# Host-transposed keys and queries, stacked score products and a first MLP block of 256 tokens

**Trace summary.** How to read it: one execution, slowest core, us unless ns; L and a number is a source line. 1 busy time by engine, 2 the same in 40 slices (tenths; PEclk the granted TensorE clock), 3 DMA queues, 4 the chain that set the end, 5 groups by cost and what they waited for, 6 DMA issues and landing times.

```text
span 666.6 us, 9696 instructions
## 1 busy us (share of the span) xinstructions
PE 636.8 (96%) x3128; PEld 518.4 (78%) x3128; DVE 439.9 (66%) x1012; ACT 366.4 (55%) x793; POOL 481.1 (72%) x646
## 2 busy tenths in 40 slices
PE   3777999999999999999999999999999999999996
PEld 2666778888788888887888888888888888888885
DVE  4888555555565555554322229988888888888885
ACT  2677444444465455443322227766676666776664
POOL 3898986778777777776776677777766677777652
PEclk9999999999999999999999999999999999999999
DMA  6536841120202020000333330000010000000001
GB/s 142 128 95 153 258 142 34 32 64 0 64 1 64 0 64 1 1 1 5 115 103 93 99 96 0 1 0 1 1 63 2 0 1 1 33 31 1 0 2 63
DMA packets 71865, 32.68 MB, mean 49 GB/s; under 512 B 49792, under 2 KB 66176, under 8 KB 71808
## 3 DMA queue, kind: packets, MB, share of 16 engines
q1 hardware_dynamic: 71808, 32.00, 17.2%
HBM read 28.84 MB, written 3.15 MB: 48 GB/s over the span
## 4 chain that ended last, share of the span: by engine, by line
PE 87%; POOL 7%; DVE 2%; issue 2%; ACT 1%; DMA 1%; DVEq 0%; SPq 0%; POOLq 0%
PE ps L546 39%; PE ps L515 39%; PE ps L460 3%; POOL arena L374 2%; PE ps L470 2%; POOL v_lo L339 2%; PE ps L481 1%; PE ps L482 1%; PE ps L483 1%; POOL v_hi L337 1%; POOL kq L382 1%; POOL arena L388 1%; DMA counts<-in_n_local_dram 1%; PE ps L446 0%; PE ps L447 0%
## 5 line engine op out<-in xcount | busy, mean ns | idle before, releaser
L515 PE MATMUL ps<-xT_hi,wi_hi 128*128 128x512 f32 x384 | 152.8, 398 | 1.2 <-issue 0.9
L515 PE MATMUL ps<-xT_hi,wi_lo 128*128 128x512 f32 x384 | 150.2, 391 | 0.0
L515 PE MATMUL ps<-xT_lo,wi_hi 128*128 128x512 f32 x384 | 149.7, 390 | 0.0
L355 POOL TENSOR_TENSOR wi_lo<-w_raw,wi_hi 128x512 fp32r<-128x512 f32 x96 | 124.4, 1296 | 8.0
L365 POOL TENSOR_TENSOR wo_lo<-w_raw,wo_hi 128x512 fp32r<-128x512 f32 x96 | 124.2, 1294 | 8.0
L350 POOL TENSOR_SCALAR wi_hi<-w_raw 128x512 fp32r<-128x512 f32 x96 | 59.3, 618 | 51.4 <-PE ps L515 51.4
L363 POOL TENSOR_SCALAR wo_hi<-w_raw 128x512 fp32r<-128x512 f32 x96 | 59.8, 623 | 46.4 <-PE ps L546 46.4
L928 DVE TENSOR_TENSOR g_lo<-ps,g_hi 128x512 fp32r<-128x512 f32 x96 | 65.9, 687 | 32.9 <-ACT g_hi L730 32.6
L730 ACT ACTIVATE g_hi<-ps 128x512 fp32r<-128x512 f32 x96 | 57.8, 602 | 51.9 <-DVE ps L922 44.1
L515 PEld LDWEIGHTS ps<-xT_hi,wi_hi 128*128 128x128 f32 x384 | 72.2, 188 | 14.8 <-issue 1.6
L515 PEld LDWEIGHTS ps<-xT_lo,wi_hi 128*128 128x128 f32 x384 | 72.2, 188 | 14.3
(11 more groups left out here) (77 smaller groups left out, 1213.2 us busy)
## 6 DMA issues: line engine op xcount, KB each, us to landing
w_raw<-in_moe_w_in_dram SPq DMA_DIRECT2D x32, 256.0 KB, 3.1
w_raw<-in_moe_w_out_dram SPq DMA_DIRECT2D x32, 256.0 KB, 3.7
arena<-in_q_dram SPq DMA_DIRECT2D x12, 256.0 KB, 2.9
arena<-in_k_dram SPq DMA_DIRECT2D x12, 256.0 KB, 3.6
arena<-in_v_dram SPq DMA_DIRECT2D x12, 256.0 KB, 3.7
out_dram<-arena SPq DMA_DIRECT2D x12, 256.0 KB, 2.1
arena<-in_v_dram SPq DMA_DIRECT2D x10, 192.0 KB, 3.1
arena<-in_v_dram SPq DMA_DIRECT2D x10, 64.0 KB, 1.9
```

Of the source, the lines that this page charges most:

```text
L355: pool.tensor_tensor(wi_lo[:, n % 2], w_raw[:, n % NF, 0:512], wi_hi[:, n % 2].bitcast(F32), ALU.subtract).then_inc(wi_lo_done, 1)
L515: mm = pe.matmul(dst, ws[:, n % 2, w], xs[:, kd, tok], start=i == 0, stop=i == 3 * KD - 1)
```

**Starting point.**

| what | value |
|---|---|
| time, median of 3 runs | 667.03 us (666.86 to 667.11) |
| profiled execution, its span | 666.6 us |
| TensorE matmul busy | 636.8 us (96%) |
| TensorE weight load busy | 518.4 us (78%) |
| VectorE busy | 439.9 us (66%) |
| ScalarE busy | 366.4 us (55%) |
| GpSimd busy | 481.1 us (72%) |
| moved by DMA | 32.7 MB, 71,865 packets |
| chain that ended last | TensorE 87%, GpSimd 7% |

**Computes.**

```python
B, H, S, D = 2, 8, 768, 64
pos = np.arange(S)
rel = pos[:, None] - pos[None, :]
is_global = pos[None, :] < 8
is_local = (rel >= 0) & (rel < 96)
scores = q @ k.transpose(0, 1, 3, 2) / np.sqrt(D) + bias      # bias: -slope of the head * distance
a = softmax(where(is_global | is_local, scores, -1e9))
x = (a @ v).transpose(0, 2, 1, 3).reshape(1536, 512)
h = x @ moe_w_in                        # 512 x 2048
x = np.maximum(0.01 * h, h) @ moe_w_out # 2048 x 512
h = x @ moe2_w_in
g = (a0 + a1*h + a2*h**2 + a3*h**3) / (1 + |b0|*|h| + |b1|*h**2 + 1e-6)
out = g @ moe2_w_out
```

**Patch.** The host lays keys and queries out transposed (head dimension on the partitions, each head's 64 rows twice, one above the other), values as rows of 512, and both weight tiles of a step side by side. One DMA brings a pair's keys and queries, one a tile's values, one a step's weights. Key and query tiles are split straight from the transfer. The low part of a query lies under its high part, so a head's scores are two matmuls with 128 rows in place of three with 64. Batches take turns tile by tile; the two last key tiles and value tiles of each batch stay in place, and GpSimd copies only the global keys and values. The first MLP now has blocks of 256, 512, 512 and 256 tokens, the second three of 512. Eight pairs run ahead of the first step (both first tiles, whose windows are 128 keys wide), and 40 within steps 0 to 39. In the first 16 steps ScalarE makes the weights' high parts. Weights have a ring of six places and are loaded anew for each block.

The sizes and blocks:

```diff
+WRING = 6
+QKRING = 4
+QRING = 3
+NF = 16
+
+BLOCKS = ((0, 0, 256), (0, 256, 512), (0, 768, 512), (0, 1280, 256),
+          (1, 0, 512), (1, 512, 512), (1, 1024, 512))
+    STEPS1 = sum(NF for mlp, _, _ in BLOCKS if mlp == 0)
+    STEPS = len(BLOCKS) * NF
+    BLOCKS1 = STEPS1 // NF
+    FIRST = BLOCKS[0][2] // P * KD
+    OVER = PAIRS - FIRST
+    ACT_WEIGHTS = NF
+    ACT_KEYS = FIRST + 2
```

The transfers:

```diff
+            def load_pair(j):
+                b_, t, hp = pair(j)
+                if j >= QKRING:
+                    sp.wait_ge(qk_lo_done, 2 * (j - QKRING + 1))
+                sp.dma_start(qk_in[:, j % QKRING].rearrange("p a c -> p (a c)"), qk_tiles[b_, t, hp]
+                             ).then_inc(qk_in_s[j % QKRING], 16)
...
+            def load_weights(n):
+                if n >= WRING:
+                    sp.wait_ge(wo_lo_done, n - WRING + 1)
+                sp.dma_start(w_raw[:, n % WRING], w_steps[block_of(n)[0], n % NF]).then_inc(w_in_s[n % WRING], 16)
...
+            def step(n, attend):
+                if attend and n == 0:
+                    load_values(3)
+                if attend and FIRST + n + 4 < PAIRS:
+                    load_pair(FIRST + n + 4)
+                if attend and n % KD == 0 and 4 <= n // KD + 3 < NT:
+                    load_values(n // KD + 3)
+                if WRING <= n + 3 < STEPS:
+                    load_weights(n + 3)
+                if ends_block(n) and n - LAG > STEPS1:
+                    store((n - LAG - STEPS1) // NF - 1)
...
+            for n in range(3):
+                load_weights(n)
...
+                for j in range(4, FIRST + 4):
+                    load_pair(j)
+                sp.wait_ge(table_done, 3 * H)
+                for n in range(3, WRING):
+                    load_weights(n)
+                for n in range(OVER):
+                    step(n, True)
```

GpSimd: the copies of global values and keys, and a step:

```diff
+            def move_values(i):
+                if keeps_globals(i):
+                    b_, t = tile_of(i)
+                    src, dst = (values[0:NGLOB, b_, s].rearrange("p a c -> p (a c)") for s in ((t + 1) % 2, t % 2))
+                    pool.wait_ge(o_ready, KD * (i + 1))
+                    pool.tensor_scalar(dst, src.bitcast(F32), 1.0, 1.0, ALU.mult, ALU.mult).then_inc(v_moved, 1)
+
+            def move_keys(j):
+                if keeps_globals(j // KD):
+                    b_, t, hp = pair(j)
+                    src, dst = (keys[:, b_, hp].rearrange("p a h c -> p (a h) c")[:, :, s * P:s * P + NGLOB]
+                                for s in ((t + 1) % 2, t % 2))
+                    pool.wait_ge(s_ready, 2 * j + 2)
+                    pool.tensor_scalar(dst, src.bitcast(F32), 1.0, 1.0, ALU.mult, ALU.mult).then_inc(k_moved, 1)
...
+                if n + 1 < STEPS:
+                    if n + 1 >= ACT_WEIGHTS:
+                        high_w_in(n + 1)
+                    low_w_in(n + 1)
+                if 0 <= n - 1 < STEPS:
+                    if n - 1 >= ACT_WEIGHTS:
+                        high_w_out(n - 1)
+                    low_w_out(n - 1)
+                if attend and j % KD == 0 and j // KD - 1 >= 2:
+                    move_values(j // KD - 1)
+                if attend and j % KD == 2 and j // KD + 1 < NT:
+                    split_values(j // KD + 1)
+                if attend and j + 1 < PAIRS:
+                    move_keys(j + 1)
+                    scale_p(j + 1)
```

TensorE: the scores, a step, and what runs ahead of the steps:

```diff
             def scores(j):
...
-                    dst = ps[:, bank_set(j) + h, c * P:W]
-                    for i, (q_part, k_part) in enumerate(((0, 0), (0, 1), (1, 0))):
-                        keys = kq[r, hp, k_part, c:2].rearrange("p a b -> p (a b)")
-                        mm = pe.matmul(dst, kq[r, hp, q_part, 2], keys, start=i == 0, stop=i == 2)
+                    dst = ps[:, s_bank(j), h * W:h * W + width(j)]
+                    query = queries[:, j % QRING, h * P:(h + 1) * P]
+                    for part in range(2):
+                        mm = pe.matmul(dst, query, keys[:, b_, hp, part, h, 0:width(j)],
+                                       start=part == 0, stop=part == 1)
                     mm.then_inc(s_ready, 1)
...
+                if attend and j + 1 < PAIRS:
+                    scores(j + 1)
+                if attend and j < PAIRS:
+                    transpose_p(j)
+                if n < STEPS - 1:
                     product_in(n)
-                    return
-                if last_pair:
-                    product_in(n, 0, SPLIT)
-                    weighted_values(j - 1)
-                    product_in(n, SPLIT)
-                elif n < 2 * STEPS - 1:
...
+                if attend and j < PAIRS:
+                    weighted_values(j)
                 if n >= LAG:
-                    product_out(n - LAG, 0)
-                    product_out(n - LAG, 1)
+                    product_out(n - LAG)
...
+                for s in range(FIRST + 2):
+                    if s <= FIRST:
+                        scores(s)
+                    if 0 <= s - 1 < FIRST:
+                        transpose_p(s - 1)
+                    if 0 <= s - 2 < FIRST:
+                        weighted_values(s - 2)
+                for n in range(OVER):
                     step(n, True)
```

ScalarE: the high parts of keys and queries (first ten pairs), and a step:

```diff
+            def high_qk(j):
+                b_, t, hp = pair(j)
+                act.wait_ge(qk_in_s[j % QKRING], 16 * (j // QKRING + 1))
+                act.activation(keys[:, b_, hp, 0, :, t % 2 * P:t % 2 * P + P],
+                               qk_in[:, j % QKRING, 0].rearrange("p (h c) -> p h c", h=2), ACT.Copy
+                               ).then_inc(qk_hi_done, 1)
+                if j >= QRING:
+                    act.wait_ge(s_ready, 2 * (j - QRING) + 2)
+                act.activation(queries[:, j % QRING], qk_in[:, j % QKRING, 1], ACT.Copy).then_inc(qk_hi_done, 1)
...
+                if n + 1 < ACT_WEIGHTS:
+                    high_w_in(n + 1)
+                if 0 <= n - 1 < ACT_WEIGHTS:
+                    high_w_out(n - 1)
+                if attend and j < PAIRS:
+                    split_p(j)
...
+                if attend and j + 1 < PAIRS:
+                    exps(j + 1)
+                if n < STEPS1:
+                    hidden1(n)
...
+                if attend and j < PAIRS:
+                    split_x(j)
...
+                if n < STEPS1:
                     high_g(n)
```

VectorE: the splits of keys and queries, and a step:

```diff
+            def high_qk(j):
+                b_, t, hp = pair(j)
+                dve.wait_ge(qk_in_s[j % QKRING], 16 * (j // QKRING + 1))
+                if t >= 2:
+                    dve.wait_ge(k_moved, keys_moved(j - 2 * KD))
+                dve.tensor_scalar(keys[:, b_, hp, 0, :, t % 2 * P:t % 2 * P + P],
+                                  qk_in[:, j % QKRING, 0].rearrange("p (h c) -> p h c", h=2),
+                                  1.0, None, ALU.mult).then_inc(qk_hi_done, 1)
+                dve.wait_ge(s_ready, 2 * (j - QRING) + 2)
+                dve.tensor_scalar(queries[:, j % QRING], qk_in[:, j % QKRING, 1], 1.0, None, ALU.mult
+                                  ).then_inc(qk_hi_done, 1)
+
             def low_qk(j):
...
+                b_, t, hp = pair(j)
+                hi, lo = (keys[:, b_, hp, part, :, t % 2 * P:t % 2 * P + P] for part in range(2))
+                dve.wait_ge(qk_hi_done, 2 * j + 1)
+                dve.tensor_tensor(lo, qk_in[:, j % QKRING, 0].rearrange("p (h c) -> p h c", h=2), hi.bitcast(F32),
                                   ALU.subtract).then_inc(qk_lo_done, 1)
+                low_half = queries[D:P, j % QRING]
+                dve.wait_ge(qk_hi_done, 2 * j + 2)
+                dve.tensor_tensor(low_half, qk_in[D:P, j % QKRING, 1], low_half.bitcast(F32),
+                                  ALU.subtract).then_inc(qk_lo_done, 1)
...
+                if 0 <= n - 1 < STEPS1:
                     low_g(n - 1)
+                if attend and j + 1 < PAIRS:
+                    negated_scores(j + 1)
+                if attend and j < PAIRS:
+                    low_p(j)
...
+                if attend and j + 2 < PAIRS:
+                    high_qk(j + 2)
+                    low_qk(j + 2)
+                if attend and j + 1 < PAIRS:
+                    inverse_sums(j + 1)
+                if n < STEPS1:
                     leaky(n)
-                elif n < 2 * STEPS:
...
+                if attend and j < PAIRS:
+                    low_x(j)
```

The host:

```diff
+    laid_out = {name: inputs[name] for name in _INS}
+    B, H, S, D = inputs['q'].shape
+    T, KD = S // P, H // 2
+
+    qk = _np.stack([inputs['k'], inputs['q']]).reshape(2, B, KD, 2, T, P, D).transpose(1, 4, 2, 6, 0, 3, 5)
+    laid_out['qk'] = _np.concatenate([qk, qk], axis=3).reshape(B, T, KD, 2 * D, 4 * P)
+    laid_out['v_rows'] = _np.asarray(inputs['v']).transpose(0, 2, 1, 3).reshape(B, S, H * D)
+    steps = []
+    for mlp in ('moe', 'moe2'):
+        w_in, w_out = inputs[mlp + '_w_in'], inputs[mlp + '_w_out']
+        w_in = w_in.reshape(KD, P, NF, P).transpose(2, 1, 0, 3).reshape(NF, P, KD * P)
```

(165 more changed lines are left out.)

498 lines of the change are left out of this document (192 added, 306 removed).

**Effect.** The kernel now needs 3.3% more time.

| kernel | median | runs | ratio to before |
|---|---|---|---|
| before | 666.94 us | 666.52 to 667.11 | |
| changed | 688.8 us | 688.36 to 690.27 | 1.0331 [1.0315, 1.0347] |

The change makes the kernel slower by 3.3%, 21.9 us. The profiled execution took 688.4 us, its span is 686.6 us.

The account below looks back on a forecast made before the run. TensorE was taken to bound the kernel once MLP steps run, with VectorE and GpSimd pacing the 256-token blocks. 41 + 90 + 177 + 44 + 62 + 264 = 678 us, put at 675 us for splits ahead; range 661 to 690 us.

Parts of the forecast that it names:

- eight without: First MLP, eight steps of 512 tokens without a pair: 44 us.
- Splits made ahead: At block boundaries, splits made ahead may return some of the 678 us sum, so 675 us was said.
- The pairs taken off the start: Ahead of the steps: ten of 18 leading pairs removed, first product_in from 69.5 to 41 us, 28 us off the path.
- A step of 512 tokens with a pair: First MLP: two transposes and two score matmuls fewer save 0.45 us; 24 steps at 7.4 us, 177 us.
- The first block of 256: First MLP's start: VectorE has about 5.2 us a step before waits, TensorE needs 4.7; step 5.6 us, block 90 us.
- The last block of 256: First MLP's end: GpSimd splits both weight tiles, 3.9 us a step where TensorE needs 2.8 us; block 62 us.
- The second MLP: After the first MLP, to the kernel's end: left at 264 us.
- strongest way to the other side: Narrow pairs finish by 36 us, VectorE's steps run without waits at 5.0 us: about 660 us; chance of faster 0.25.

**Why the prediction was right in direction and wrong in size.**

The prediction was slower, 675 us, within 661 to 690 us; measured were 688.8 us. The direction and the two places of the loss were right, the size was not: the kernel lost 21.9 us, not 8 us. The time was a sum of stages, 678 us: 41 us to the first `product_in`, 90 us for the first block of 256 tokens, 177 us for 24 steps of 512 tokens with a pair of heads, 44 us for eight without, 62 us for the last block of 256, 264 us for the second MLP. The same stages measured 44.0, 99.7, 169.0, 41.8, 60.6 and 267.3 us; 4.2 us between the first `product_in` and ScalarE's first `g_hi`, the instruction that times the steps here, stood in no term. That is 686.6 us, the span. Splits made ahead were said to give back 3 us, to 675 us; the last block shows three steps of 2.9 us for it, but stays only 1.4 us below its term.

**Main cause of the outcome: the blocks of 256 tokens.** They halve TensorE's work on the MLP in a step, but neither a pair's work nor GpSimd's weight splits, and turn 16 steps at TensorE's rate into 32 at theirs. With three blocks of 512 tokens and all else kept, the kernel took 664.3 us, 24.5 us less. In the first block VectorE set the step: with the high splits of keys and queries moved to ScalarE the block took 90.6 us, not 99.7 us, and the kernel 679.7 us. In the last GpSimd did: with the weights' high parts there on ScalarE the step fell from 3.92 to 2.88 us and the kernel took 682.0 us. With both it took 669.9 us; what is left to 664.3 us was not split further.

**The pairs taken off the start: right in kind, too large.** It was said that the first `product_in` moves from 69.5 to 41 us, 28 us off the path. It moved from 64.4 to 44.0 us, 20.4 us. The 69.5 us were misread: the chain of waits only turns to TensorE there, at the second step's `product_in`; the first step's had been laced into the last leading pairs since 64.4 us. The eight leading pairs took 3 us longer than said, and the gain at the start was 7.6 us smaller than forecast.

**A step of 512 tokens with a pair: better than said.** Forecast 7.4 us, measured 7.04 us where 7.8 us stood before; 24 of them took 169 us, not 177 us. Which part of the new layout saves the more was not run by itself.

**The first block of 256: the term that failed.** It was said that VectorE has 5.2 us of work in a step and that the step takes 5.6 us, 90 us for the block. It took 6.23 us, 99.7 us. VectorE as the limit was right, and its work was not priced too low: with GpSimd's low splits of the weights cut to 8 columns, VectorE was busy for 72.57 us of the block, 4.54 us a step. What failed is the 0.4 us that the 5.6 us allow for all waits. The change gives VectorE four splits of keys and queries to a pair, read from SBUF, where it had one, read from PSUM, at 411 to 426 ns. From SBUF they wait for the GpSimd instruction under way: the 128x256 high split of the keys took 283 ns at least and 1012 ns in the median, and ended 0.14 to 0.16 us after GpSimd's instruction in 37 of 38 cases. In the block the four took 2.78 us a step; at their least durations they would take 1.38 us, so the waits inside them are an estimated 1.4 us a step. With GpSimd's low splits cut, the median of the high split fell to 298 ns, the block to 83.2 us and the kernel to 673.6 us in one timed run.

The Trainium skill, "SBUF — State Buffer", section "Who interferes with whom", says that VectorE and GpSimd share one pair of SBUF ports under an exclusive lock: a VectorE instruction in a 2-port mode, or with two SBUF inputs against a GpSimd instruction that reads SBUF, waits until the other has ended. The trace agrees, with VectorE's ends 0.15 us and 0.29 us after GpSimd's. The page also says that a VectorE instruction with at most one SBUF input, outside those modes, does not contend; the kernel before agrees, with 411 to 426 ns over all 48 pairs for the low split that reads one input from PSUM and one from SBUF.

**The last block of 256: right.** Forecast 3.9 us a step by GpSimd's four splits and 62 us for the block; measured 3.92 us in most steps, and 60.6 us. (To the first g_hi of the second MLP it is 66.5 us; 5.9 us of that are put to the second MLP, by which its first g_hi came late in the kernel before: 11.34 us after the last one of the first MLP, where a step takes 5.44 us.)

**The second MLP: near, 264 us said.** Measured were 261.4 us from its first g_hi and the same 5.9 us, 267.3 us, against 268.3 us in the kernel before. Weights loaded anew for each block (78.4 MB moved, 32.7 MB before) cost nothing that shows: its steps are 5.44 us in both.

The forecast's strongest way to the other side needed VectorE's steps at 5.0 us without waits. Even with GpSimd's low splits cut, and some waits still there, they took 5.2 us.

**What to carry to other kernels.**

Cutting a block in half halves only the work that scales with it: write down, for each engine, the part of a step that doesn't (weight splits, a pair of heads), and compare it with the smaller TensorE time before paying steps for a shorter start. When an operand moves from PSUM to SBUF, price VectorE's instruction anew, with what is left of GpSimd's instruction under way added wherever the two overlap. And a row where the chain changes engines is not the first use of that engine: look at the timeline for the first matmul.

**What the runs showed of the hardware.**

A `tensor_scalar` of 128x256 fp32 from SBUF to SBUF took 282 ns at least on VectorE, with GpSimd at rest, and up to 1407 ns beside it. VectorE's pair work that reads PSUM did not stretch in the same kernel: the score reduction took 426 ns at most (418 in the median), the low part of the probabilities 693 ns (692), that of x 296 ns (288).

TensorE's granted clock, even in kernels that keep it busy for 90%, fell to its lower level (1.2 of 2.4 GHz) for a few microseconds after short gaps. Windows of the changed kernel in its first steps (columns as before; the clock is the third figure from the end):

```profile
48.00:52.00 4.00, 3.15 (x24) 2.66 (x22) 3.49 (x11) 3.27 (x9) 3.69 (x5) 1.00 0.89 312
52.00:56.00 4.00, 2.03 (x11) 1.80 (x11) 3.30 (x13) 2.07 (x6) 1.86 (x4) 0.78 0.86 281
56.00:60.00 4.00, 4.00 (x30) 4.00 (x28) 3.45 (x5) 2.40 (x8) 3.92 (x5) 0.80 0.15 61
60.00:64.00 4.00, 3.15 (x24) 2.59 (x22) 3.35 (x13) 2.97 (x9) 3.28 (x5) 1.00 0.61 194
```

In the two stretches from 48 to 56 us TensorE was busy for 3.15 and 2.03 of 4 us; from 55.9 us on 256-column matmuls started 0.21 us apart, as against 0.12 us at 44.2 us. From 57.7 us on they were 0.12 us apart again. Over the first block the mean was 0.97, and 1.00 with GpSimd's low splits cut or with the high splits of keys and queries on ScalarE. The clock took some 3 us of TensorE's time in the block at most (an estimate, 0.03 of 99.7 us), while TensorE sat idle for 16.7 us; how much of the two gains it is was not measured. The Trainium skill, "TensorE: Matmul & The Clock Gate", Part 1, says that an idle TensorE is passed half its clock pulses; the spacing of 0.21 against 0.12 us agrees.
